# Feature-major loads of 112 partitions, chained first loads, and other fillers in the prelude of a delta-rule and MLP kernel

### Which function is being tuned?

```python
k_n = k / (np.linalg.norm(k, axis=-1, keepdims=True) + 1e-06)
state = np.zeros((B, H, D, D))
for t in range(S):
    kt, vt, bt = k_n[:, :, t], v[:, :, t], beta[:, :, t, None]
    y[:, :, t] = np.einsum('bhd,bhde->bhe', q[:, :, t], state)
    v_old = np.einsum('bhde,bhd->bhe', state, kt)
    state = state + bt[:, :, :, None] * np.einsum('bhd,bhe->bhde', kt, vt - v_old)
x = y.transpose(0, 2, 1, 3).reshape(B * S, H * D)        # 3072 x 384
x = (x @ w_a) * (x @ w_b) @ w_out                        # d_ff 1536
h = x @ w_in                                             # d_ff 2048
out = (np.maximum(h, 0) + alpha * np.minimum(h, 0)) @ w_out2
```

### What was edited?

The host lays k and q out with the features of both halves and 16 rows of zeros between in one array of 128 rows, so that one load fills partitions 0 to 111 (`BOTH`) instead of two of 48 rows each; the last slot, which must have its two halves in different slots, is loaded by two loads of 64 rows. The memsets of those slots go, and the waits for them. In SyncE, the second v, the second pair's k and the first nine weight loads wait each for the load before it. The copy low8 of the first pair goes from ScalarE to GpSimd. GpSimd's scaling of v stands behind the steps of the inverse in `seq`. Twelve fillers instead of nine stand at the start, 2 to 5 instead of 2 behind each step of the inverse, one step more has them, and 7 instead of 3 stand behind the last.

```diff
--- before.py
+++ after.py
@@ -126,7 +126,7 @@
         su = sb("su", [P, 2, 2, UH, D])
         y_sb = sb("y_sb", [P, U, P])
 
-        gz, consts, padded = sem("gz"), sem("consts"), sem("padded")
+        gz, consts = sem("gz"), sem("consts")
         vinit = sem("vinit")
         b_ld, al_ld, na_ok = sem("b_ld"), sem("al_ld"), sem("na_ok")
 
@@ -211,15 +211,16 @@
 
 
         seq = [("LK", 0, 0), ("LK", 0, 1)] + [("LT0", i, e) for i in range(2) for e in range(2)]
-        seq += [("LT", 1, 0), ("LT", 1, 1), ("LV", 0), ("LV", 1), ("LK", 1)] + [("WL", n) for n in range(RG)] + [("VS", 0), ("VS", 1)]
-        seq += [("F", 3)] * 9 + [("SQ", 0), ("KS", 0), ("SQ", 1), ("KS", 1), ("KN", 0), ("KI", 0)]
+        seq += [("LT", 1, 0), ("LT", 1, 1), ("LV", 0), ("LV", 1), ("LK", 1)] + [("WL", n) for n in range(RG)]
+        seq += [("F", 3)] * 12 + [("SQ", 0), ("KS", 0), ("SQ", 1), ("KS", 1), ("KN", 0), ("KI", 0)]
         seq += [("GK", 0), ("GE", 0, 0), ("GE", 0, 1), ("DG0", 0), ("GK", 1), ("GE", 1, 0), ("GE", 1, 1), ("DG0", 1), ("IN", 0)]
-        seq += [("GQ", 0), ("GQ", 1), ("GC",), ("LOW", 0, EB), ("GG", 2, 0), ("LOW", 0, BB), ("GG", 3, 0), ("GG", 2, 1), ("GG", 3, 1)]
-        for n in range(4, 15):
-            seq += [("F", 3, R16 + n)] * 2
+        seq += [("GQ", 0), ("GQ", 1), ("LOW", 0, EB), ("GC",), ("GG", 2, 0), ("LOW", 0, BB), ("GG", 3, 0), ("GG", 2, 1), ("GG", 3, 1)]
+        for n, some in ((4, 2), (5, 2), (6, 2), (7, 2), (8, 2), (9, 2), (10, 3), (11, 3), (12, 4), (13, 4), (14, 5), (15, 5)):
+            seq += [("F", 3, R16 + n)] * some
         for n in range(1, ROWS + 1):
             seq += [("ROW", 0, n)]
-        seq += [("XT", 0)] + [("F", 3, ROWS)] * 3
+        seq += [("VS", 0), ("VS", 1)]
+        seq += [("XT", 0)] + [("F", 3, ROWS)] * 7
 
         seq += [("PT", 0, 0, 0), ("PT", 0, 1, 0)]
         beside0 = {(0, "H2"): [("PT", 0, 1, 1), ("SQ", 2)], (0, "H3"): [("KS", 2)], (0, "HY"): [("XL", 0, 0, T)],
@@ -376,10 +377,12 @@
                                 yv[T * y_half(h) + e:T * y_half(h) + e + n, :, h // 2, lo:hi]
                                 ).then_inc(x_ld, 16)
 
+        BOTH = slice(0, T + D)
+
         def load_kq(queue, p, e):
-            queue.dma_start(kqz(p)[LOW[0], e, 0:4], kq[p, e, 0].rearrange("d s (w t) -> d s w t", t=T)).then_inc(kq_ld[p % 2], 16)
-            queue.dma_start(kqz(p)[LOW[1], e, 0:3], kq[p, e, 1, :, 0:3].rearrange("d s (w t) -> d s w t", t=T)).then_inc(kq_ld[p % 2], 16)
-            queue.dma_start(kqz(p)[LOW[1], e, 4], kq[p, e, 1, :, 3].rearrange("d (w t) -> d w t", t=T)).then_inc(kq_ld[p % 2], 16)
+            queue.dma_start(kqz(p)[BOTH, e, 0:3], kq[p, e, BOTH, 0:3].rearrange("d s (w t) -> d s w t", t=T)).then_inc(kq_ld[p % 2], 16)
+            for h, rows in enumerate(HALVES):
+                queue.dma_start(kqz(p)[rows, e, 3 + h], kq[p, e, rows, 3].rearrange("d (w t) -> d w t", t=T)).then_inc(kq_ld[p % 2], 16)
 
         def other_blocks(engine, c):
             for i in (2, 3):
@@ -397,29 +400,33 @@
                     sp.dma_start(k_raw[0][:, e].rearrange("p w d -> p (w d)"), kr[0, :, e]).then_inc(k0_ld[e], 16)
                 elif kind == "LT0":
                     _, i, e = st
-                    if i:
-                        sp.wait_ge(vinit, 4)
-                    for h, rows in enumerate(LOW):
-                        two = slice(1, 4 + h, 2 + h) if i else slice(0, 3, 2)
-                        sp.dma_start(kq0[rows, e, two], kq[0, e, h, :, i:i + 3:2].rearrange("d s (w t) -> d s w t", t=T)
-                                     ).then_inc((qt0_ld if i else kt0_ld)[e], 16)
+                    if i == 0:
+                        sp.dma_start(kq0[BOTH, e, 0:3:2], kq[0, e, BOTH, 0:3:2].rearrange("d s (w t) -> d s w t", t=T)
+                                     ).then_inc(kt0_ld[e], 16)
+                    else:
+                        sp.dma_start(kq0[BOTH, e, 1], kq[0, e, BOTH, 1].rearrange("d (w t) -> d w t", t=T)).then_inc(qt0_ld[e], 16)
+                        for h, rows in enumerate(HALVES):
+                            sp.dma_start(kq0[rows, e, 3 + h], kq[0, e, rows, 3].rearrange("d (w t) -> d w t", t=T)
+                                         ).then_inc(qt0_ld[e], 16)
                 elif kind == "LT":
                     _, p, e = st
-                    if p < 3:
-                        sp.wait_ge(padded, p)
-                    else:
+                    if p > 2:
                         for b in range(2):
                             sp.wait_ge(*is_full(b, "HY", 2 * p - 3))
                     load_kq(sp, p, e)
                 elif kind == "LK":
                     p = st[1]
-                    if p >= 2:
+                    if p == 1:
+                        sp.wait_ge(v_ld[1], 16)
+                    else:
                         for hf in range(2):
                             sp.wait_ge(*is_full(hf, "HS", 2 * p - 3))
                     sp.dma_start(k_raw[p % 2][:].rearrange("p c w d -> p c (w d)"), kr[p]).then_inc(k_ld[p % 2], 16)
                 elif kind == "LV":
                     c = st[1]
-                    if c == 2:
+                    if c == 1:
+                        sp.wait_ge(kq_ld[1], 96)
+                    elif c == 2:
                         sp.wait_ge(v_ok, 1)
                     elif c > 2:
                         for hf in range(2):
@@ -429,7 +436,11 @@
                     n = st[1]
                     i, u = divmod(n, NU)
                     which, _, f = tile_units(i)[u]
-                    if n >= RG:
+                    if n == 0:
+                        sp.wait_ge(k_ld[1], 16)
+                    elif n < RG:
+                        sp.wait_ge(w_ld[n - 1], 16)
+                    else:
                         sp.wait_ge(unit_ok, n - RG + 1)
                         if n - RG < NU:
 
@@ -498,7 +509,7 @@
                 kind = st[0]
                 if kind == "GK":
                     c = st[1]
-                    pe.wait_ge(kt0_ld[c], 32)
+                    pe.wait_ge(kt0_ld[c], 16)
                     for j in range(UH):
                         for hf in range(2):
                             for h, rows in enumerate(LOW):
@@ -507,7 +518,7 @@
                     mm.then_inc(gk_full, 1)
                 elif kind == "GQ":
                     c = st[1]
-                    pe.wait_ge(qt0_ld[c], 32)
+                    pe.wait_ge(qt0_ld[c], 48)
                     pe.wait_ge(gk_free, 2 * c + 2)
                     for j in range(UH):
                         for hf in range(2):
@@ -782,6 +793,8 @@
                 elif kind == "LOW":
 
                     _, p, n = st
+                    if (p, n) == (0, EB):
+                        continue
                     act.wait_ge(solve, NSOL * p + (R8 if n == EB else R16) + 1)
                     if n == EB:
                         act.copy(low8[:], bass.AP(inv[:].tensor, EB * SB + EB, [[SB * SB, P], [BB * SB + BB, 2], [1, EB], [SB, EB]])
@@ -907,7 +920,6 @@
             dve.memset(warm[:], 1.0).then_inc(vinit, 1)
             dve.wait_ge(vinit, 1)
             dve.memset(inv[:].rearrange("p c r -> p (c r)")[:, 0:SB * SB:SB + 1], 1.0).then_inc(vinit, 1)
-            dve.memset(kq0[:, :, 3:5], 0.0).then_inc(vinit, 1)
 
 
             SQ = SB * SB
@@ -1185,7 +1197,6 @@
 
         @block.gpsimd
         def _(pool):
-            pool.memset(kq1[1][:, :, 3:5], 0.0).then_inc(padded, 1)
             pool.memset(ident[:], 0.0).then_inc(gz, 1)
             pool.wait_ge(gz, 1)
             pool.affine_select(out=ident[:], in_=ident[:], compare_op=ALU.not_equal, fill=1.0, base=0,
@@ -1203,8 +1214,6 @@
                 pool.affine_select(out=upper[quad(i), 1], in_=upper[quad(i), 1], compare_op=ALU.is_gt,
                                    fill=0.0, base=0 if i % 2 else -SB, pattern=[[1, T]], channel_multiplier=-1).then_inc(consts, 1)
             pool.wait_ge(consts, MASKS)
-            pool.memset(kq1[0][:, :, 3:5], 0.0).then_inc(padded, 1)
-            pool.wait_ge(padded, 2)
 
             pool.wait_ge(gk_free, 2)
             other_blocks(pool, 0).then_inc(dgp_ok, 1)
@@ -1219,7 +1228,11 @@
             ins.then_inc(pick_ok, 1)
             for st in seq:
                 kind = st[0]
-                if kind == "VS":
+                if kind == "LOW" and st[1:] == (0, EB):
+                    pool.wait_ge(solve, R8 + 1)
+                    pool.tensor_copy(low8[:], bass.AP(inv[:].tensor, EB * SB + EB, [[SB * SB, P], [BB * SB + BB, 2], [1, EB], [SB, EB]])
+                                     ).then_inc(low_ok, 1)
+                elif kind == "VS":
                     c = st[1]
                     p, j = divmod(c, 2)
 
@@ -1253,7 +1266,8 @@
     def by_feature(x):
 
         y = x.reshape(2, B // 2, H // 2, 2, S // (2 * T), 2, T, D)
-        return y.transpose(4, 5, 3, 7, 0, 1, 2, 6).reshape(S // (2 * T), 2, 2, D, 2, B * H // 4, T)
```

(6 more changed lines are left out.)

### What did one profiled run look like?

One profiled execution on the slowest core, in us unless ns is written; L12 is line 12 of the kernel. 1 busy time (PEld: TensorE's weight loads), 2 busy tenths in 40 slices (PEclk: granted clock), 3 DMA queues, 4 the chain that ended last, 5 costly groups with the idle time before them and its releaser, 6 DMA issues.

```text
span 1009.2 us, 23146 instructions
## 1 busy us (share of the span) xinstructions
PE 986.9 (98%) x9823; PEld 828.3 (82%) x9823; DVE 557.7 (55%) x883; ACT 374.1 (37%) x698; POOL 111.3 (11%) x109
## 2 busy tenths in 40 slices
PE   5899999999999999999999999999999999999998
PEld 4468878897888898888888788889788888888898
DVE  7869764565765444676344495445477443322433
ACT  3345345552324342324343322434132433312433
POOL 4125554450000010000001000001000000000000
PEclk9999999999999999999999999999999999999999
DMA  9248889788965566875557786457666456766662
GB/s 219 77 147 284 287 277 286 246 289 261 268 188 158 168 204 202 233 228 173 160 161 234 210 249 182 153 160 219 192 185 188 142 158 196 225 191 193 192 191 80
DMA packets 88117, 203.34 MB, mean 201 GB/s; under 512 B 11568, under 2 KB 31152, under 8 KB 87536
## 3 DMA queue, kind: packets, MB, share of 16 engines
q1 hardware_dynamic: 87584, 201.56, 65.9%
q10 hardware_dynamic: 432, 0.30, 0.1%
HBM read 166.04 MB, written 31.46 MB: 196 GB/s over the span
## 4 chain that ended last, share of the span: by engine, by line
PE 95%; DVE 3%; issue 1%; DMA 1%; ACT 0%; SPq 0%; POOL 0%; DVEq 0%; POOLq 0%
PE bank L477 29%; PE bank L478 28%; PE bank L479 28%; PE bank L535 2%; PE bank L639 1%; PE bank L560 1%; PE bank L585 1%; PE bank L604 1%; PE bank L591 1%; PE bank L588 1%; PE bank L633 1%; PE bank L636 1%; DMA kq<-in_kq_dram 1%; PE bank L516 0%; PE bank L505 0%
## 5 line engine op out<-in xcount | busy, mean ns | idle before, releaser
L882 ACT CAST g_hi<-g_sb 128x512 fp32r<-128x512 f32 x168 | 104.2, 620 | 243.0 <-DVE g_sb L1161 152.8
L477 PE MATMUL bank<-x_hi,w_two 128*128 128x512 f32 x432 | 169.8, 393 | 0.0
L478 PE MATMUL bank<-x_lo,w_two 128*128 128x512 f32 x432 | 168.5, 390 | 0.0
L479 PE MATMUL bank<-x_hi,w_two 128*128 128x512 f32 x432 | 168.2, 389 | 0.0
L1166 DVE SCALAR_TENSOR_TENSOR g_sb<-f_sb,neg_alpha,e_sb 128x512 f32<-128x512 f32 x96 | 75.7, 789 | 165.4 <-ACT f_sb L877 165.3
L1172 DVE TENSOR_TENSOR g_lo<-g_sb,g_hi 128x512 fp32r<-128x512 f32 x168 | 121.2, 721 | 68.2 <-ACT g_hi L882 67.9
L477 PE MATMUL bank<-w_two,g_hi 128*128 128x384 f32 x384 | 130.8, 341 | 0.0
L479 PE MATMUL bank<-w_two,g_lo 128*128 128x384 f32 x384 | 128.8, 335 | 0.0
L478 PE MATMUL bank<-w_two,g_hi 128*128 128x384 f32 x384 | 128.6, 335 | 0.0
L1161 DVE TENSOR_TENSOR g_sb<-e_sb,bank 128x512 f32<-128x512 f32 x72 | 49.4, 686 | 137.3 <-PE bank L479 137.0
L477 PE MATMUL bank<-m_hi,w_two 128*128 128x512 f32 x288 | 115.8, 402 | 0.0
(11 more groups left out here) (126 smaller groups left out, 1360.2 us busy)
## 6 DMA issues: line engine op xcount, KB each, us to landing
w_two<-split_scratch SPq DMA_DIRECT2D x340, 384.0 KB, 3.5
split_scratch<-w_two SPq DMA_DIRECT2D x68, 384.0 KB, 4.5
v_raw<-in_v_dram SPq DMA_DIRECT2D x12, 384.0 KB, 4.3
out_dram<-o_sb SPq DMA_DIRECT2D x23, 192.0 KB, 3.7
kq<-in_kq_dram SPq DMA_DIRECT2D x10, 384.0 KB, 5.8
k_raw<-in_kr_dram SPq DMA_DIRECT2D x5, 768.0 KB, 6.7
w_ring<-in_win_dram SPq DMA_DIRECT2D x16, 192.0 KB, 4.3
w_ring<-in_wout_dram SPq DMA_DIRECT2D x16, 192.0 KB, 4.4
```

Of the source, the lines that this page charges most:

```text
L477: pe.matmul(dst, lhs_hi, rhs_hi, start=start, stop=False)
L478: pe.matmul(dst, lhs_hi, rhs_lo, start=False, stop=False)
L479: return pe.matmul(dst, lhs_lo, rhs_hi, start=False, stop=stop)
L882: act.copy(g_hi[:, j % GR], g_sb[:, j % GR]).then_inc(gh_ok, 1)
```

### What were the times without the change?

| | before |
|---|---|
| median of 3 runs | 1011.4 us (1010.59 to 1012.77) |
| the profiled execution, its own time | 1011.05 us |
| its span | 1009.2 us |
| TensorE (PE) busy | 986.9 us, 98% |
| VectorE (DVE) busy | 557.7 us, 55% |
| ScalarE (ACT) busy | 374.1 us, 37% |
| GpSimd (POOL) busy | 111.3 us, 11% |

### What did the forecast say?

TensorE sets the pace from about 68 us, after a serial prelude bound by its chain of waits. Savings of 0.25 + 0.9 + 1.15 = 2.3 us off 1011.4 gave 1009.1 us, range 1007.3 to 1010.7.

### What happened to the run time?

New time over old: 1.0034, so close to no change.

The changed kernel took 1014.89 us (median of 18 runs, 1013.62 to 1018.0), the kernel before 1011.35 us in the same series. The ratio is 1.0034, with a 95% interval of 1.0027 to 1.0041: slower by 0.34%, where I had forecast 0.23% less time and a range of 1007.3 to 1010.7 us.

The account below looks back on a forecast made before the run.

Parts of the forecast that it names:

- low8: In the serial prelude, VectorE's 0.89 us wait for ScalarE's late small copy goes, since GpSimd is idle: 0.9 us off.
- The step that failed: Serial prelude before about 68 us: each microsecond off its waits comes off the end; the TensorE-paced rest is carried over whole.
- A second step: Later and serial loads of v, k and weights are needed only after 40 us, so priced at nothing.
- The join: TensorE's first H2, clock 0.58 from 42 to 46 us: denser fillers before it keep the clock up, 1.15 us off.
- The wide load of k: Prelude start, k awaited until 8.13 us: one load of 112 partitions is quicker, limited by cold fillers; 0.25 us off.
- The strongest other way: TensorE drains fillers late at low clock; nine chained weight loads delay x beyond 65 us: about 1013.8 us; slower had chance 0.08.

### Why was the prediction wrong?

**The main cause.** The kernel got slower because its new fillers made TensorE's program 60 instructions longer (42 by 21 more matmuls and their weight loads, the rest by their waits) and so moved the borders of the 256-instruction blocks in which the program is fetched, in a stretch of small matmuls on the chain that sets the end. With the borders in their new places TensorE used up a block 2.8 to 5.1 us after its border, and the next block could be run only 4.1 to 5.6 us after it. TensorE stood still five times between 49 and 70 us, 5.66 us in all. Three runs show that the place of the borders does it. The kernel before, with only 30 tiny matmuls added to move its program by the same 60 instructions, rose from 1011.5 to 1018.0 us; its profiled execution, the lowest of four, took 4.1 us more than that of the kernel before, 3.63 of it in stalls at the same five places of the code. The changed kernel, with the same matmuls but the repeated waits of its fillers taken out (10 instructions longer than before, not 60), fell from 1014.9 to 1010.4 us. That same kernel moved back to 60 by 25 tiny matmuls took 1014.8 us.

The Trainium skill, Runtime: NRT & Kernel Launch, section "Instruction fetch mechanics", says that instructions come in 16 KiB blocks of 256, fetched by the sequencer while the current one runs, and that the cost of a border is "mostly hidden". The trace agrees with the block (79 transfers, 1.29 MB) and not with the second part for this stretch, where a border cost 0.48 to 1.55 us.

**The step that failed.** The prediction said that "a microsecond taken from its chain of waits should be a microsecond off the end", and priced the fillers by TensorE's clock and their own time alone. The stretch behind the join (the point where the first chunk's chain starts with H2 on the finished inverse) was taken as fixed. The microseconds were taken: the changed kernel started HS 1.85 us ahead, of 2.3 us forecast. The 5.66 us of stalls behind it turned this into a loss. The rows at hand had the sign: TensorE's stall of 5.8 us at 14.7 us, with "issue" as its cause and in the middle of like matmuls, was named as a fact but not asked about. It was such a fetch, and it ended at the same place within a block as the five new ones.

A second step failed with it: the serial loads of v, k and weights were priced at nothing. Without them the stalls of the changed kernel summed to 3.37 us and not 5.66, and the one at the start of HY fell from 0.95 to 0.10 us, though a lower clock in that run kept most of this from the total (1014.3 against 1014.9 us).

**The three terms of the sum, for themselves.**
- The join, forecast 1.15 us from a higher clock: about right. The granted clock from 42 to 46 us went from 0.58 to 1.00, H3 started 1.92 us after H2's start instead of 2.89, and from H2's start to HS it took 0.88 us less. With the old loads, low8 on GpSimd, the new fillers less nine of them and no repeated waits, the kernel took 1008.99 us against 1010.72 with low8 alone. In these two traces the way from H2's start to HS took 1.21 us less (6.75 instead of 7.96); the inverse also started 1.01 us earlier (at 13.50 us instead of 14.51), which the forecast did not count for the fillers.
- low8, forecast 0.9 us: 0.66 us by the medians (1010.72 us with it alone, ratio 0.9994, 0.9985 to 1.0003), and 0.65 us in the trace, where the transpose of the finished inverse began at 39.50 us instead of 40.15. The wait of 0.89 us went, and the two multiplies that VectorE runs beside GpSimd's copy took 1.50 us instead of 1.29.
- The wide load of k, forecast 0.25 us: not borne out, and its sign is not settled. In the changed kernel the first product of k started at 8.76 us where it started at 8.13. But over all the traces this start lies between 7.73 and 8.92 us in the eight kernels with wide loads, and between 7.83 and 8.97 in the six with the old ones, so one pair of traces shows nothing. The forecast took a rate of 345 GB/s, reached later by loads of 128 partitions, as a sign that one wide load is quicker; the DMA engines moved 217 GB/s in the first 8 us of the changed kernel, against 200 before. With the old loads put back, the kernel without the repeated waits took 0.55 us less (1009.88 against 1010.43), and the one with nine fillers fewer besides took 0.63 us less (1008.99 against 1009.62); each pair's intervals overlap.

**The strongest other way** gave about 1013.8 us, close to what came, but by another road, so the nearness is luck. It named two things. The first, fillers drained late at the low clock, is real but was not what happened here: in the kernel without the repeated waits 42 fillers took 10.96 us and held H2 back by 1.6 us, and with nine fewer H2 started 1.55 us earlier (1010.43 to 1009.62 us). In the changed kernel's own trace they ended at 40.93 us, before the transposed inverse was there at 41.25, since the clock rose earlier (0.90 from 31 to 36 us, and 0.62 in the kernel without the repeated waits). The second was that the serial loads would hold the loads of x back beyond 65 us. SyncE issued them from 52.55 us on, and from 53.57 in the kernel before, so this did not happen. What the serial loads did was to lengthen the stalls, as said above. In the kernel with fewer fillers and no such stalls it made no difference that shows to leave them out (1009.4 against 1009.6 us).

**What stays open.** Why the transfer of a block started 1.1 to 1.5 us after the border before it in the stretch from 47 to 60 us of the kernel before, and 1.2 to 3.3 us after it in the changed one, is not shown. The serial loads have a part in it, since without them the transfer that ends the first stall started 1.0 and not 2.3 us after its border; the transfers of x were not tried by themselves. The kernel before with 30 tiny matmuls lost 6.5 us by its median, where the changed kernel lost 3.5 with its borders at the same places. Its trace is of an execution that lost 4.1; the rest is in no trace.

### What carries over to other kernels?

Where TensorE runs small matmuls one after the other on a critical chain, count instructions, not only microseconds. A filler, and a repeated wait on a semaphore, move every border of the 256-instruction blocks behind them. A stall with "issue" as its cause in the middle of a run of like matmuls is the sign; the compiled program tells whether such stalls lie multiples of 256 instructions apart, and a handful of tiny matmuls put in where the engine is idle anyway tests it in one run. A border inside a run of like matmuls is not bad by itself: the kernel before had one after 23 of the 64 matmuls of an H2 and did not stall, with 3.7 to 4.0 us from border to border. What counts is whether the next block is there when the last is used up, and waits for data inside a block give it time; that last part is how I read the two traces, and no run moved a wait alone. Count too how long fillers take at the low clock before putting them ahead of work that matters.

### What did the runs show of the hardware?

- The program of TensorE comes in transfers of 16 KB, 256 instructions each. In the changed kernel they started 1.2 to 3.3 us after the border before, took 0.9 to 1.8 us, and the first matmul of the block came 1.3 to 1.5 us after the transfer ended. After the border at 50.08 us the transfer ran from 51.24 to 52.63 us, and the first matmul of the block came at 54.16.
- With no other transfer under way, in the changed kernel without the serial loads, a block was still ready only 3.5 us after the border before it: passed at 48.91, transfer 50.03 to 50.96, matmul at 52.39 us.
- The same kind of fetch at the start, while the first loads were under way, held TensorE for 5.80 us in the kernel before and 4.00 us in the one after. The loads make the difference: the stall was 5.38 to 5.98 us in the traces of all six kernels with the old loads, and 3.41 to 4.05 us in those of all eight with the wide ones, whatever their fillers.
- A wait that a filler repeats takes a place in the program though it is long fulfilled. Taking 50 such waits out of the changed kernel shortened TensorE's program from 20,292 to 20,242 instructions.
- A GpSimd copy of 0.93 us beside two multiplies of VectorE lengthened them from 1.29 to 1.50 us.
